# Attention's transposes as 64x64 products in a new unit order, with the first Fourier work put between attention's last units

### What does this kernel compute?

```python
# attention: B, H, S, D = 4, 8, 768, 40
for t in range(S):
    y[:, :, t] = einsum('bhd,bhde->bhe', r_t, state)
    Sa = einsum('bhde,bhe->bhd', state, a_t)
    state = state * w_t[:, :, None, :] - einsum('bhd,bhe->bhde', Sa, b_t) + einsum('bhd,bhe->bhde', v_t, k_t)
# first mixer, on y as (4, 768, 320)
mixed = real(fft(fft(x, axis=1), axis=2))
u = x + mixed
x = u + relu(layernorm(u) @ w_ch1) @ w_ch2                  # 320 -> 1280 -> 320
# second mixer
u = x + (relu(x.T @ w_tok1) @ w_tok2).T                     # 768 -> 256 -> 768
out = u + relu(u @ w_ch1) @ w_ch2                           # 320 -> 1536 -> 320
```

### What does the change do?

The four transposing units become 16 products each on 64x64 quarters, against a 64-wide identity (`eye`) or its negative. `tokb`, `tokk` and `tokd` now fill three stretches of one pair of banks, and one ACT copy empties all three where three copies did. `xsd` and `ut` move from single banks to pairs; the order of the units on every engine, the banks and several waits are new, with `xt` one group nearer, `upd_b` ahead of `upd_k`, and the `tok` transfer (`cp`) ahead of the store. In the drain, DVE folds piece 0 of the Fourier operands (two thirds of batch 0) behind the last `n8` and pieces 1 and 2 behind the last `ru`; PE does piece 0's first products behind the last `ut` and `ru`, in banks that attention and the Fourier stage now share. In the Fourier stage itself, the root, statistics and scale of the first norm move ahead of later work.

```diff
-ORDER_SP = [("store", -5), ("cp", -4), ("vb", -4), ("va", -2), ("e", 0), ("rr", -3)]
-ORDER_DVE = [("du2", -3), ("m1", -2), ("xt", -4), ("u", -3), ("xs", -2), ("y", -4), ("m2", -2), ("n8", -2), ("suff", 0), ("aa", -1),
-             ("ak", -1), ("rv", -3), ("decay", 0), ("ru", -3)]
-ORDER_POOL = [("bt", -1), ("t_neg", -2), ("xs2", -2), ("at", -1), ("kt", 0), ("nt0", -1), ("mt0", -1)]
-ORDER_PE = [("abk", -1), ("sol0", -2), ("tokd", -1), ("tokb", -1), ("res1", -2), ("rv", -3), ("sol1", -2), ("ru", -3), ("nn0", -1),
-            ("res2", -2), ("y_s", -3), ("n2", -1), ("y_k", -3), ("sol2", -2), ("n2t", -1), ("y_b", -3), ("m1", -1), ("res3", -2),
-            ("n4", -1), ("upd_k", -3), ("upd_b", -3), ("n4t", -1), ("sol3", -2), ("xsd", -2), ("m2", -1), ("rhs_v", -1), ("n8", -1),
-            ("rhs_a", -1), ("ut", -2), ("tokk", 0), ("m3", -1)]
-ORDER_ACT = [("rhs", -1), ("m3", -1), ("ut", -2), ("du0", -1), ("tokd", 0), ("tokb", 0), ("res1", -1), ("tokk", 0), ("du1", -1),
-             ("nn0", 0), ("res2", -1), ("n2", 0), ("n2t", 0), ("res3", -1), ("n4", 0), ("n4t", 0), ("xsd", -1)]
-
-BANKS = {"abk": (True, 0), "upd_k": (True, 1), "y_s": (True, 0), "ru": (True, 1), "rv": (True, 0), "tokd": (True, 1), "m3": (True, 1), "nn0": (False, 0), "n2": (False, 0), "n2t": (False, 1), "m1": (False, 0), "n4": (False, 1), "n4t": (False, 0), "m2": (False, 0), "n8": (False, 1), "xsd": (False, 1), "ut": (False, 0), "tokb": (False, 0), "tokk": (False, 1), "y_k": (True, 0), "y_b": (True, 0), "upd_b": (True, 1)}
+ORDER_SP = [("cp", -4), ("store", -5), ("vb", -4), ("va", -2), ("e", 0), ("rr", -3)]
+ORDER_DVE = [("xs", -2), ("m2", -2), ("n8", -2), ("suff", 0), ("aa", -1), ("ak", -1), ("decay", 0), ("rv", -3), ("ru", -3), ("du2", -2), ("m1", -1), ("xt", -3), ("u", -2), ("y", -3)]
+ORDER_POOL = [("bt", 0), ("xs2", -1), ("at", 0), ("nt0", 0), ("mt0", 0), ("kt", 1), ("t_neg", 0)]
+ORDER_PE = [("m3", -2), ("tokd", -1), ("sol0", -2), ("abk", -1), ("res1", -2), ("tokk", -1), ("tokb", -1), ("rv", -3), ("sol1", -2),
+            ("nn0", -1), ("ru", -3), ("res2", -2), ("y_s", -3), ("n2", -1), ("n2t", -1), ("sol2", -2), ("upd_b", -3), ("upd_k", -3),
+            ("m1", -1), ("res3", -2), ("n4", -1), ("y_k", -3), ("n4t", -1), ("sol3", -2), ("y_b", -3), ("xsd", -2), ("m2", -1),
+            ("rhs_v", -1), ("n8", -1), ("rhs_a", -1), ("ut", -2)]
+ORDER_ACT = [("n4t", -1), ("xsd", -2), ("rhs", -1), ("ut", -2), ("m3", -1), ("du0", -1), ("res1", -1), ("tok", 0), ("du1", -1),
+            ("nn0", 0), ("res2", -1), ("n2", 0), ("n2t", 0), ("res3", -1), ("n4", 0)]
+
+BANKS = {"abk": (True, 0), "upd_k": (True, 1), "upd_b": (True, 1), "y_s": (True, 0), "ru": (True, 1), "rv": (True, 0), "tokd": (True, 1), "m3": (True, 0),
+         "nn0": (False, 1), "n2": (False, 0), "n2t": (False, 1), "m1": (False, 0), "n4": (False, 1), "n4t": (False, 0), "m2": (False, 1), "n8": (False, 0),
+         "xsd": (True, 1), "ut": (True, 1), "tokb": (True, 1), "tokk": (True, 1), "y_k": (True, 0), "y_b": (True, 0)}
+TOK_AT = {"tokk": 0, "tokb": HA * D, "tokd": 2 * HA * D}
 PORT_AFTER = {"kt": ("suff", 0), "mt0": ("decay", 1), "xs2": ("y", -2)}
-EMPTY = {"m3": 1, "ut": 2, "du0": 1, "r": 2, "res1": 1, "du1": 1, "rv": 2, "cp": 2, "res2": 1, "ru": 2, "du2": 1, "vb": 2, "res3": 1, "u": 1, "xsd": 1}
+EMPTY = {"m3": 1, "n8": 1, "ut": 2, "du0": 1, "r": 2, "res1": 1, "du1": 1, "rv": 2, "cp": 2, "res2": 1, "ru": 2, "du2": 1, "vb": 2, "res3": 1, "u": 1, "xsd": 1, "xt": 2}
...
-    tok_of = [sb(f"tok_of{i}", [P, 2, H, D]) for i in range(NTOK)]
-    tok = sb("tok", [P, 2, H, D])
-    tokd = [sb(f"tokd{i}", [P, H, D]) for i in range(NTOK)]
+    tok_of = [sb(f"tok_of{i}", [P, 2, 3, HA * D]) for i in range(NTOK)]
+    tok = sb("tok", [P, 2, 2, HA, D])
...
-                sp.wait_ge(done["tokb"], n + 1)
-                sp.wait_ge(done["tokk"], n + 1)
-                passed(sp, "upd_b", n)
+                passed(sp, "upd_k", n)
                 passed(sp, "y_b", n)
-                sp.dma_start(tok[:, :, :, :].rearrange("p i j d -> p (i j d)"),
-                             tok_of[n % NTOK][:, :, :, :].rearrange("p i j d -> p (i j d)")).then_inc(ready["cp"], 16)
+                sp.dma_start(tok[:, :, :, :, :].rearrange("p q i a d -> p q (i a d)"),
+                             tok_of[n % NTOK][:, :, 0:2, :].rearrange("p q i c -> p q (i c)")).then_inc(ready["cp"], 16)
...
-            if name in ("tokb", "tokk"):
+            passed(act, {"rhs": "rhs_a", "du0": "sol0", "du1": "sol1", "tok": "tokb"}.get(name, name), n + 1)
+            if name == "tok":
                 passed(act, "upd_k", n - NTOK + 1)
-                src = heads(bank[name])[:, :, 0:D]
-                if name == "tokb":
-                    nc.scalar.mul(tok_of[n % NTOK][:, 0, :, :], src, -1.0).then_inc(done["tokb"], 1)
-                else:
-                    nc.scalar.copy(tok_of[n % NTOK][:, 1, :, :], src).then_inc(done["tokk"], 1)
-            if name == "tokd":
                 if n >= NTOK:
                     act.wait_ge(done["y"], n - NTOK + 1)
-                nc.scalar.copy(by_pair(tokd[n % NTOK]), pair_heads("tokd")).then_inc(done["tokd"], 1)
+                nc.scalar.copy(tok_of[n % NTOK][:, :, :, :].rearrange("p q i c -> p q (i c)"), bank["tokb"][:, :, 0:3 * HA * D]).then_inc(ready["tok"], 1)
...
+                if name == "res3" and n == NG - 1:
+                    for eo in (0, 1):
+                        early.head(act, 0, eo)
+                    act.wait_ge(done["y"], NG - 1)
+                    store(act, NG - 2, 1)
...
-                nc.scalar.copy(flat(ut), bank["ut"][:, :]).then_inc(ready["ut"], 1)
+                nc.scalar.copy(by_pair(ut), pair_tokens("ut")).then_inc(ready["ut"], 1)
 
         windows(ORDER_ACT, run, empty)
-        act.wait_ge(done["y"], NG - 1)
-        store(act, NG - 2, 1)
-        for eo in (0, 1):
-            early.head(act, 0, eo)
...
-                if name == "ru" and n == NG - 1:
-                    early.tokens_folded(dve, 0)
-                    for eo in (0, 1):
-                        early.channels_folded(dve, 0, eo)
-                    for eo in (0, 1):
-                        early.rest(dve, 0, eo)
...
-                passed(dve, "upd_b", n + 1)
+                passed(dve, "upd_k", n + 1)
                 dve.wait_ge(done["xs2"], n + 1)
                 nc.vector.tensor_tensor(by_pair(xt[n % 2]), pair_heads("upd_k"), by_pair(xs2[n % 2]), ALU.add).then_inc(done["xt"], 1)
+                nc.vector.memset(spare[1][0:1, 0:1], 0.0).then_inc(ready["xt"], 1)
...
+            if name == "y" and n != NG - 2:
+                result(n)
+            if name == "n8" and n == NG - 1:
+                early.tokens_folded(dve, 0)
+                for eo in (0, 1):
+                    early.channels_folded(dve, 0, eo)
+            if name == "xt" and n == NG - 2:
+                result(n)
+                for eo in (0, 1):
+                    early.rest(dve, 0, eo)
+            if name == "ru" and n == NG - 1:
+                early.tokens_folded(dve, 1)
+                for eo in (0, 1):
+                    early.channels_folded(dve, 1, eo)
+                early.tokens_folded(dve, 2)
...
-            if name == "tokd":
-                for a, b, par in every:
-                    last = mm(out[tok_half(par ^ b), b, a * D:a * D + D], decay[dims(b), 2 * a + par, 0:C], eye[dims(b), 0:D])
-                last.then_inc(filled["tokd"], 1)
-            if name == "tokb":
-                take(n, "ut", -2)
-                for a in range(HA):
-                    last = nc.tensor.transpose(out[:, a * P:a * P + P], bt[:, 2 * a:2 * a + 2, :].rearrange("p q t -> p (q t)"), ident[:, :])
-                    took(n, a, last, ("ut", -2))
-                last.then_inc(filled["tokb"], 1)
+            if name in ("tokd", "tokb", "tokk"):
+                src = {"tokd": decay, "tokb": bt, "tokk": kt}[name]
+                if name == "tokd":
+                    take(n, "ut", -2)
+                for a, b, par in every:
+                    c = TOK_AT[name] + a * D
+                    q = tok_half(par ^ b if name == "tokd" else par)
+                    last = mm(out[q, b, c:c + D], src[dims(b), 2 * a + par, 0:C], (neg_eye if name == "tokb" else eye)[dims(b), 0:D])
+                    if name == "tokd":
+                        took(n, 4 * a + 2 * b + par, last, ("ut", -2))
+                last.then_inc(filled[name], 1)
...
+                take(n, "tok", 2)
                 for a, b, par in every:
                     h = 2 * a + par
-                    last = mm(out[tok_half(par), b, a * C:a * C + C], ut[dims(b), h, :], r_raw[dims(b), 0, h, :])
+                    last = mm(out[tok_half(par), b, a * C:a * C + C], ut[own(b), h, :], r_raw[own(b), 0, h, :])
+                    took(n, 4 * a + 2 * b + par, last, ("tok", 2))
...
-                take(n, "n4", 1)
-                for a in range(HA):
```

(176 more changed lines are left out.)

79 lines of the change are left out of this document (38 added, 41 removed).

### What does the profiler show before the change?

One profiled execution on the slowest core, in us unless ns is written; L12 is line 12 of the kernel. 1 busy time (PEld: TensorE's weight loads), 2 busy tenths in 40 slices (PEclk: granted clock), 3 DMA queues, 4 the chain that ended last, 5 costly groups with the idle time before them and its releaser, 6 DMA issues.

```text
span 967.3 us, 48214 instructions
## 1 busy us (share of the span) xinstructions
PE 929.4 (96%) x21324; PEld 892.2 (92%) x21324; DVE 496.7 (51%) x930; ACT 348.4 (36%) x756; POOL 300.9 (31%) x354
## 2 busy tenths in 40 slices
PE   6899999999999968999999999999999999999998
PEld 4798888898888868999999999999999999999998
DVE  4476767676767649763344433337733223322322
ACT  3466655566655624431222211132322112212210
POOL 6466565656565533964000000029400000000000
PEclk9999999999999989999999999999999999999999
DMA  5368566678666432223000000002000000000000
GB/s 167 112 187 280 189 193 200 205 217 269 205 215 202 144 107 72 83 63 101 1 0 0 0 0 0 0 0 83 14 1 22 21 0 27 14 20 14 7 20 20
DMA packets 47936, 84.01 MB, mean 87 GB/s; under 512 B 5936, under 2 KB 27440, under 8 KB 47888
## 3 DMA queue, kind: packets, MB, share of 16 engines
q1 hardware_dynamic: 46272, 79.28, 25.9%
q0 software_dynamic: 880, 3.69, 1.2%
q10 hardware_dynamic: 736, 0.48, 0.2%
HBM read 67.69 MB, written 7.86 MB: 78 GB/s over the span
## 4 chain that ended last, share of the span: by engine, by line
PE 87%; issue 3%; DVE 3%; POOL 2%; ACT 1%; SPq 1%; DMA 1%; DVEq 0%; POOLq 0%; ACTq 0%
PE d_bank L1490 14%; PE d_bank L1504 13%; PE pp L481 11%; PE c_bank L1504 11%; PE c_bank L1490 11%; PE pr L481 9%; PE ps L481 4%; POOL at L260 2%; PE t_bank L1639 2%; PE t_bank L1626 2%; PE f_bank L1218 2%; PE ps L677 1%; PE ps L537 1%; PE c_pre L1474 1%; PE d_pre L1474 1%
## 5 line engine op out<-in xcount | busy, mean ns | idle before, releaser
L1406 ACT ACTIVATE d_h_hi<-d_bank 128x384 fp32r<-128x384 f32 x96 | 47.1, 491 | 197.3 <-PE d_bank L1490 197.3
L1443 DVE SCALAR_TENSOR_TENSOR d_h_lo<-d_bank,d_h_hi 128x384 fp32r<-128x384 f32 x96 | 53.4, 557 | 72.1 <-ACT d_h_hi L1406 72.1
L1406 ACT ACTIVATE c_h_hi<-c_bank 128x384 fp32r<-128x384 f32 x80 | 37.4, 489 | 143.9 <-PE c_bank L1490 143.9
L1504 PE MATMUL d_bank<-w_lo,d_h_hi 128*128 128x320 f32 x288 | 89.0, 309 | 0.0
L1504 PE MATMUL d_bank<-w_hi,d_h_lo 128*128 128x320 f32 x288 | 89.0, 309 | 0.0
L1504 PE MATMUL d_bank<-w_hi,d_h_hi 128*128 128x320 f32 x288 | 89.0, 309 | 0.0
L1504 PE MATMUL c_bank<-w_hi,c_h_hi 128*128 128x320 f32 x240 | 74.8, 312 | 0.0
L1504 PE MATMUL c_bank<-w_hi,c_h_lo 128*128 128x320 f32 x240 | 74.2, 309 | 0.0
L1504 PE MATMUL c_bank<-w_lo,c_h_hi 128*128 128x320 f32 x240 | 74.1, 309 | 0.0
L1455 DVE TENSOR_TENSOR d_o<-d_bank,u_all 128x320 f32<-128x320 f32 x24 | 11.8, 492 | 111.0 <-PE d_bank L1504 111.0
L1528 POOL TENSOR_TENSOR t_x_lo<-u_all,t_x_hi 128x320 fp32r<-128x320 f32 x6 | 5.1, 881 | 190.1 <-ACT t_x_hi L1523 190.1
(11 more groups left out here) (259 smaller groups left out, 2740.5 us busy)
## 6 DMA issues: line engine op xcount, KB each, us to landing
e_raw<-in_e SPq DMA_DIRECT2D x72, 256.0 KB, 4.3
r_raw<-in_c SPq DMA_DIRECT2D x24, 768.0 KB, 4.3
tok<-tok_of SPq DMA_DIRECT2D x24, 320.0 KB, 2.7
e_raw<-in_e SPq DMA_DIRECT2D x24, 260.5 KB, 4.0
va<-in_c SPq DMA_DIRECT2D x24, 160.0 KB, 2.5
vb<-in_c SPq DMA_DIRECT2D x23, 160.0 KB, 2.7
attention_out<-yout SPq DMA_DIRECT2D x92, 40.0 KB, 1.9
stage<-in_moe_w_ch POOLq DMA_DIRECT2D x4, 640.0 KB, 4.5
```

The source lines that it names most:

```text
L1406: nc.scalar.activation(h_hi[:, m, :], bank[m % 4][:, 0:TW], ACT.Relu).then_inc(h_hi_done, 1)
L1443: nc.vector.scalar_tensor_tensor(h_lo[:, m, :], bank[m % 4][:, 0:TW], 0.0, h_hi[:, m, :].bitcast(F32), ALU.max, ALU.subtract).then_inc(h_l ...
L1504: last = nc.tensor.matmul(bank[4 + t % 2][:, 0:E], lhs, rhs, start=(m == 0 and i == 0), stop=(m == NM - 1 and i == 2))
```

### What were the times without the change?

| quantity | value |
|---|---|
| median of 3 runs | 968.36 us |
| the profiled execution's own time, its span | 969.15 us, 967.3 us |
| busy: PE, PEld, DVE, ACT, POOL | 929.4, 892.2, 496.7, 348.4, 300.9 us |
| instructions on PE | 21324 |
| 200 to 250 us (attention's loop): PE, DVE, ACT, POOL busy | 48.58, 34.36, 29.98, 30.42 us; PEclk 1.00 |
| 345 to 360 us (the drain): PE, DVE busy | 8.93, 7.33 us; PEclk 0.81 |
| 360 to 384 us (first Fourier work): PE, DVE busy | 21.39, 22.24 us; PEclk 0.91 |
| copy of 320 columns, of 512 columns on ACT (`du`, `ut`) | 0.42, 0.59 us |

### What was expected?

TensorE, busy 48.6 of 50 us, was taken to bound attention's loop: 0.74 us a pass less 0.15 for waits leaves 14 us, plus 6 for the drain and 1 for the norm, 21 together: 947 us, 936 to 961 eight times in ten.

### What happened to the run time?

The kernel now needs 1.4% more time.

| | before | after |
|---|---|---|
| median (range, 4 runs each) | 968.35 us (967.46 to 969.36) | 982.44 us (981.4 to 983.42) |
| ratio, 95% interval | | 1.0144 (1.013 to 1.0157): slower |
| span of the profiled execution | 967.3 us | 981.6 us |
| start to the second abk unit | 34.46 us | 38.13 us |
| from there to the last abk of the loop, 22 passes | 291.64 us (13.26 a pass) | 297.06 us (13.50 a pass) |

`abk` is the unit that multiplies `at` with `bt` and `kt`; a pass is counted from one to the next. The kernel lost 14.3 us of span: 3.7 at the start, 5.4 in the loop, 5.2 behind it. TensorE was busy 5.5 us less and the kernel was slower, so the time went into waits.

A forecast was written before the change was run, and what follows sets the result against it.

The forecast's parts named there:

- The price of a unit: Attention's loop: a transposing unit on the whole array holds TensorE 0.60 us, 16 products on 64x64 quarters 0.48 us.
- two entries: Attention's loop: units ahead of whole-array ones, stretched to 0.61 us while quarters run empty; 2 x 0.13 = 0.26 us saved.
- The new waits: Attention's loop: ru's wait for ACT's long copy and the existing wait for POOL's at; 0.15 us a pass taken off.
- The feared one: Attention's loop: ru shares its pair of banks with the tokens and waits for ACT's one long copy, about 1 us.
- The drain: Behind the loop: earlier tok transfer, and folds and first products falling into TensorE's gaps, 6 us gained for all.
- the gaps: Drain: TensorE stands still 3.70 us behind the solve; the last y waits 3.42 us for the tok transfer.
- The folds: Drain: folds and first products, 5 us of DVE's work and 4 us of TensorE's at reduced clock, fall into gaps.
- the 2 us that were forecast for it: Drain: the tok transfer, before queued behind a store, now goes first, worth about 2 us.
- the 1 us for the norm: Fourier stage: 1 us gained for the norm, counted beside the drain's 6 us.
- The other side: Loop: shared banks and token copy make a pass 13.7 us, 11 more; drain returns 5: 974 us; slower: 0.09.

### Why was the prediction wrong?

The forecast was 947 us, 21 less than before. The kernel took 982.4, 14.1 more than 968.35.

**The main cause.** The loop was taken to be bound by what its units cost TensorE, because TensorE was busy 48.6 of 50 us. In 5 of its 13.25 us a chain through GpSimd and VectorE is as long as TensorE's own work, so that time saved on TensorE there becomes a wait; three of the four units that were made cheaper lie there. And the new orders made other hand-overs longer, first of all by letting an instruction of GpSimd run beside one of VectorE. The work moved into the drain cost another 7 us.

The names: `rhs_a` is the product of xs with at, `abk` the products of at with bt and kt, whose results VectorE masks as aa and ak, and `rv` the product behind them in the same banks. In both kernels GpSimd's at starts when rhs_a is done, then come VectorE's scan suff, aa and ak, and rv starts 0.10 us behind the end of ak: 5.05 us from rhs_a to rv before, 5.21 after. The pass in three stretches, from starts in the traces (us):

| stretch | before | after | after, with bt moved away from xs |
|---|---|---|---|
| rhs_a to abk | 2.27 | 2.60 | 2.60 |
| abk to rv | 2.78 | 2.61 | 2.61 |
| rv to the next rhs_a | 8.16 | 8.26 | 8.02 |

Two runs show it. Making one of the four transposing units, tokb, small in the kernel before shortened it from 0.58 to 0.47 us and left the pass at 13.22 us (13.26 before) and the kernel at 967.0 us (968.03 for the kernel before beside it), since rv waited for VectorE's mask of ak all the same. In the changed kernel, one product of GpSimd, bt, moved away from VectorE's xs, with TensorE's work untouched, took the pass from 13.50 to 13.26 us and the kernel from 982.44 to 976.57 us. TensorE's busy time agrees: 46.6 of 50 us after the change for 48.6 before, in a longer pass.

**The price of a unit was right, its worth was not.** Step: four units at 0.12 us each and two entries at 0.13 us give 0.74 us a pass, 18 us in all. The small units do take 0.47 us for 0.56 to 0.60 and the stretched entries are gone. The Trainium skill, "TensorEngine Tiling (Array Packing)", Key Properties, says that a change of tiling mode drains the engine first; the trace of the kernel before agrees, with 0.61 us for a unit ahead of a whole-array one against 0.48. But in the old order tokb and tokd lie between abk and rv, where VectorE's masks were as late as TensorE: ak ended 0.10 us ahead of rv. And ut and tokk lie between rhs_a and abk, for which GpSimd's at was the last to come: abk already waited for it, 0.18 and 0.22 us in the two passes read. Only xsd, 0.71 us before and 0.36 after, lies outside both. In the new order tokk and tokb are both between abk and rv, and that stretch went from 2.78 to 2.61 us and no further. Step that failed: what the units cost TensorE is what the change is worth. What was missing is a question: what does the next unit wait for, and does that come sooner too?

**The new waits were sized at 0.15 us a pass.** The feared one, of the product ru on ScalarE's one long copy of the tokens, is not there; that copy took 0.96 us, as estimated. Others are: rv on ak, 0.28 us (tokb at 0.75 us for 0.47); the product that reads xsd on rv_t, which VectorE does behind the decay scan, 0.45 us; rhs_a on xs, 0.23; m3 on VectorE's nn about 0.3 and tokd on ScalarE's ut copy 0.36, about 1.6 us in all, each read from starts in the trace. They outweigh the shorter units and entries, roughly 0.9 us, and the waits that stood before: a pass is 0.24 us longer. The stretch from rhs_a to abk grew by 0.33 us: the shared pair of banks puts ut, its copy, tokd and sol0 one behind the other ahead of abk. That this order is the reason is read from the trace; no run tested it. That the waits can't be added up is shown by the run with VectorE's mask rv_t put back ahead of the scan: a hold-up of 0.46 us went, 0.36 came back, and the kernel took 981.53 us.

**The collision of GpSimd with VectorE was not looked for.** bt, moved to the head of GpSimd's order, runs beside xs, which takes 0.88 us for 0.49. Undone alone, this gave 5.9 us, about all that the loop had lost: rhs_a no longer waited for xs, and the stretch ahead of it went from 8.26 to 8.02 us. So without the collision the new attention's loop is even with the old one; it isn't faster.

**The drain was to give 6 us; moving Fourier work into it cost about 7.** With the folds and first products put back behind the drain the kernel took 975.18 us for 982.44. The prediction asked whether the gaps had room and whether DVE was full, and not what each engine has to wait for ahead of its next unit. TensorE was made to wait for the split tables at the head of the drain, 8.85 us; with that wait just ahead of the products that read them the kernel took 977.37 us, 5.1 less. The folds were counted at their price alone. They went from 3.5 us (1.55 and four of 0.49) to 9.4 us (346.2 to 355.6) beside the split; with the wait late, rv_t and then TensorE's product waited for them 3.58 us. Moved behind the masks they were back at 0.48 us each, clear of the split, but held up VectorE's du2, which the solve needs, and the kernel took 977.69. At the last group's ut product this kernel is still about 3 us behind the one with the moved work put back (28.2 and 25.6 us behind the last abk). The earlier transfer of the tokens may have helped: with the Fourier work put back, the stretch from the last abk to the end was 638.2 us in its profile for 641.2 before, but the same drain came out 3.5 us apart in two profiles, so that the 2 us that were forecast for it and the 1 us for the norm are neither shown nor refuted.

**The start was put at nothing.** Six profiles of kernels with the new attention reach the second abk at 36.3 to 38.8 us, two with the old one at 33.9 and 34.5. In the profiles of both kernels TensorE stands several times for 1.2 to 2.5 us in the first pass with no releaser in the profile. The granted clock from 20 to 33 us, 0.74 after and 0.88 before, doesn't explain it: with tokb alone made small in the kernel before it was 0.74, too, and the second abk came at 33.9. Each new pass has 48 more products. The cause stays open: whether it is their number or the order wasn't tried.

**The other side as it was told.** It had 974 us, with a pass of 13.7 us through waits on the shared banks and the token copy. The direction was right and the pass took 13.5 us, in part by luck: nothing waited long for the token copy, and what brought the loop back to its old length was one move on GpSimd, which it did not name. The drain, which it took as a gain of 5 us, and the start, which it left out, made up the rest.

### What carries over to other kernels?

A TensorE that is busy 97% of a software pipeline can still be bound, over a part of each pass, by its hand-overs: before a unit's saving is counted, find the next unit that waits for another engine, and ask whether that engine is ready sooner too. If its result comes 0.1 us ahead of the product, everything saved in front of it becomes a wait. In a reordering, look for the pairs of VectorE and GpSimd instructions that will newly run side by side, and put a wait at the instruction that needs it, not at the head of a section. Work moved into a gap of one engine goes into the order of the others as well, and holds up what stands behind it there.

### What did the runs show of the hardware?

VectorE instructions with two inputs in SBUF are lengthened when a GpSimd tensor instruction runs beside them: xs 0.49 to 0.88 us, the decay scan 1.24 to 1.71, a fold of 128x322 from 0.49 to 2.10 us beside GpSimd's three products for the split tables, of 2.05 us each. Those with one input in PSUM are not: mt took 0.68 us beside GpSimd's xs2 and 0.69 clear of it. The Trainium skill, "SBUF — State Buffer", Who interferes with whom, says that such an instruction contends with a GpSimd instruction that reads SBUF, and that the one issued second is blocked until the first is done. The traces agree: three of the four folds took as long as one of these products. In the loop the second one was lengthened by 0.14 or 0.15 us less than it ran beside the first: xs by 0.39 us, with 0.53 us beside bt, and the scan by 0.47, with 0.62 us beside nt. With bt moved away, xs was issued ahead of GpSimd's xs2 and took 0.49 us, while xs2 took 0.94 for 0.73 in the kernel before.

GpSimd is slowed by long runs of such instructions as well: its three casts of the tables took 3.55 us beside VectorE's folding work and 2.37 in the kernel before, the three products 2.05 us each for 1.82. With the folds moved clear of them the casts were back at 2.37 us.

TensorE's granted clock was 0.50 of 2.4 GHz, that is the lower level of 1.2 GHz, in the second part of the 8.85 us stand (350 to 355 us) and until 360. It was back at full from 366 to 368 us and fell again in a stretch where TensorE was busy 0.03 of 2 us (368 to 370). The first Fourier products (371.8 us on, 194 columns) came 0.21 us apart at 0.50, and those behind them with the clock back at full (377.6 on, 192 columns) 0.11. This is not the change's doing alone: in the kernel before the first ones came 0.21 us apart, too, with 0.50 from 360 to 364 us.
